# Probability tiles transposed by DMAs and 32x32 blocks instead of by TensorE, in attention followed by a mixture of experts

### Which function is being tuned?

```python
q_pool = q.reshape(B, H, S // 2, 2, D).mean(axis=3)
scores = scale * np.matmul(q_pool, k.transpose(0, 1, 3, 2))
scores = scores - np.max(scores, axis=-1, keepdims=True)
attn = np.exp(scores)
attn = attn / (np.sum(attn, axis=-1, keepdims=True) + 1e-09)
x = np.matmul(attn, v)                 # heads side by side: 4 x 576 x 512
# per token, e is the argmax of x @ w_gate, or the token before's e:
h = np.maximum(x[b, s] @ w1[e], 0.0)
out[b, s] = p[e] * (h @ w2[e])
```

### What was edited?

TensorE no longer transposes the full probability tiles. ScalarE writes each exponential sorted into four groups, by which 32 of the 128 keys of its chunk they belong to (`by_part`), two tiles to a buffer, three buffers in a ring. For each half head (two tiles) four DMAs of 288 KB take one group of 32 columns each from all 128 partitions and lay it on 32 partitions (`cross`), 2304 B a row. VectorE then transposes 32x32 blocks, 128x768 elements an instruction, six a head, straight into pT (`turn`). The weighing is in three parts, spread over the phase, and comes two heads after the scores instead of one; so there is one more phase at the end. The output copies change place: oT, the tail's pT and oT's tail go from VectorE to ScalarE. K^T is loaded to partitions 0 to 63 alone, and the rest is worked out from there into partitions 64 to 127; the host no longer doubles it. q is summed in place. V, x and the early expert weights move at other points of the SP queue. The tail tile's transposes stay on TensorE.

```diff
-LAST = HEADRUNS + 1
-OUT_AFTER = 5
-CODES_AFTER = 5
+LAST = HEADRUNS + 2
+HALVES = 2
+PER = FULL // HALVES
+SUB = 32
+PARTS = P // SUB
+THIRDS = 3
+TC = KC // THIRDS
+RING = 3
...
-    qsum = sb("qsum", [P, 2, 2, NQ])
     qstack = [sb(f"qstack{i}", [P, 2, QCOLS], F32R) for i in range(2)]
     kstack = [sb(f"kstack{i}", [P, 2, SEQ], F32R) for i in range(2)]
-    probs = [sb(f"probs{side}", [P, FULL, SEQ]) for side in range(2)]
+    probs = [sb(f"probs{n}", [P, PARTS, PER, KC, SUB]) for n in range(RING)]
+    crossed = [sb(f"crossed{half}", [P, PARTS, PER, KC, SUB]) for half in range(HALVES)]
...
-    pT = sb("pT", [P, KC, BANK])
+    pT = sb("pT", [P, THIRDS, FULL, TC, P])
...
+    def probs_of(head, half):
+        return probs[(HALVES * head + half) % RING]
+
+    def wait_probs_crossed(eng, head, half):
+        n = HALVES * head + half - RING
+        if n >= 0:
+            eng.wait_ge(crossed_in[n % HALVES], 16 * PARTS * (n // HALVES + 1))
+
+    def wait_crossed(eng, head, half):
+        eng.wait_ge(crossed_in[half], 16 * PARTS * (head + 1))
+
+    def wait_turned(eng, head, half, third):
+        eng.wait_ge(turned[half], THIRDS * head + third + 1)
...
-            sp.dma_start(kraw[:, side], k_t[p, side]).then_inc(k_loaded[side], 16)
+            sp.dma_start(kraw[0:DH, side], k_t[p, side]).then_inc(k_loaded[side], 16)
...
+        def cross(head, half):
+            for i in range(PER):
+                wait_round_used(sp, head, PER * half + i)
+            if head:
+                wait_turned(sp, head - 1, half, THIRDS - 1)
+            for to in range(PARTS):
+                sp.dma_start(crossed[half][to * SUB:(to + 1) * SUB].rearrange("b of i c a -> b of (i c a)"),
+                             probs_of(head, half)[:, to].rearrange("p i c a -> p (i c a)")).then_inc(crossed_in[half], 16)
...
-            if projected(f) and side == 0:
-                store_x(out_pair(f))
-            if side == 1 and 2 <= p < NPAIR:
-                wait_turn(sp, 2 * (p - 2) + 2, "o_tail")
-                load_v(p)
+            if side == 1 and 2 <= p - 1 < NPAIR:
+                wait_turn(sp, 2 * (p - 1), "o_tail")
+                load_v(p - 1)
+            if f == EARLY_FROM + 2:
+                early_rows_back()
+            if scored(f):
+                cross(f, 0)
+                cross(f, 1)
             if p + 1 < NPAIR:
                 sp.wait_ge(q_split, 2 * (p - 1) + side + 1)
                 load_q(p + 1, side)
                 sp.wait_ge(k_split, 2 * (p - 1) + side + 1)
                 load_k(p + 1, side)
+            if projected(f) and side == 1:
+                store_x(out_pair(f))
...
-            if f == EARLY_FROM + 8:
-                early_weights(2)
             if f == EARLY_FROM + 7:
                 early_slots()
+            for n in range(1, DC):
+                if f == EARLY_FROM + 7 + n:
+                    early_weights(n)
...
     def round_k(unit, buf, side):
-        return unit.tensor_scalar(kstack[buf][:, side], kraw[:, side], 1.0, 1.0, ALU.mult, ALU.mult)
+        return unit.tensor_scalar(kstack[buf][0:DH, side], kraw[0:DH, side], 1.0, 1.0, ALU.mult, ALU.mult)
 
     def rest_k(unit, buf, side):
-        return unit.tensor_tensor(kstack[buf][DH:P, side], kraw[DH:P, side], kstack[buf][DH:P, side].bitcast(F32), ALU.subtract)
+        return unit.tensor_tensor(kstack[buf][DH:P, side], kraw[0:DH, side], kstack[buf][0:DH, side].bitcast(F32), ALU.subtract)
...
-        def turn(f, c):
-            side = (f - 1) % 2
-            dst = bank(f, c)
-            wait_bank(pe, f, c)
-            if c == 0:
-                wait_round_used(pe, f - 1, FULL - 1)
-            for i in range(FULL):
-                last = nc.tensor.transpose(dst[:, i * P:(i + 1) * P], probs[side][:, i, c * P:(c + 1) * P], ident[:])
-            last.then_inc(turn_full, 1)
...
-        def weigh(f):
-            g = f - 1
-            p, side = g // 2, g % 2
+        def weigh(f, third):
+            head = f - 2
+            p, side = head // 2, head % 2
             v = vraw[p % 2][:, side]
-            dst = bank(f, "o")
-            wait_bank(pe, f, "o")
-            if side == 0:
-                pe.wait_ge(v_loaded[p % 2], 16 * (p // 2 + 1))
-            for c in range(KC - 1):
-                half = c % 2
-                if c == KC - 3:
-                    wait_turn_used(pe, f, KC - 3)
-                    wait_turn_used(pe, f, KC - 2)
-                nc.tensor.matmul(dst[half * DH:(half + 1) * DH, :], v[:, c, :], pT[:, c, :], start=(c < 2), stop=False)
-            wait_turn_used(pe, f, KC - 1)
+            dst = bank(f, "o").rearrange("p (i q) -> p i q", q=P)
+            if third == 0:
+                wait_bank(pe, f, "o")
+                if side == 0:
+                    pe.wait_ge(v_loaded[p % 2], 16 * (p // 2 + 1))
+            for half in range(HALVES):
+                wait_turned(pe, head, half, third)
+            for c in range(TC - 1):
+                nc.tensor.matmul(dst[c * DH:(c + 1) * DH], v[:, third * TC + c, :], pT[:, third, :, c, :], start=(third == 0), stop=False)
             for half in range(2):
-                cols = slice(half * BANK // 2, (half + 1) * BANK // 2)
-                last = nc.tensor.matmul(dst[half * DH:(half + 1) * DH, cols], v[:, KC - 1, :], pT[:, KC - 1, cols],
-                                        start=False, stop=True)
-            last.then_inc(turn_full, 1)
+                tiles = slice(half * PER, (half + 1) * PER)
+                last = nc.tensor.matmul(dst[half * DH:(half + 1) * DH, tiles], v[:, third * TC + TC - 1, :], pT[:, third, tiles, TC - 1, :],
+                                        start=False, stop=(third == THIRDS - 1))
+            last.then_inc(part_weighed if third < THIRDS - 1 else o_full, 1)
...
         for f in PHASES:
             if f < 2:
                 first_score(f)
+            elif scored(f):
+                score(f, 0)
+            if tail_weighed(f):
+                weigh_tail(f)
             if weighed(f):
-                turn(f, 0)
-            if scored(f) and f >= 2:
-                score(f, 0)
-            if weighed(f):
-                turn(f, 1)
-                turn(f, 2)
+                weigh(f, 0)
             if scored(f):
                 score(f, 1)
             if f == 0:
                 keep_warm(12)
-            if weighed(f):
-                turn(f, 3)
-                turn(f, 4)
             if scored(f):
                 score(f, 2)
             if weighed(f):
-                turn(f, 5)
+                weigh(f, 1)
             if f == LAST:
                 early_transposes(pe)
             if projected(f):
-                output(f, "out", (2, 3) if f % 2 else (0, 1))
+                output(f, "out", (0, 1) if f % 2 else (2, 3))
             if f == LAST:
                 output(f, "out_last", (0, 1))
             if scored(f):
                 score(f, 3)
-            if f == EARLY_FROM + 1:
-                turn_codes(f)
             if f == 0:
                 keep_warm(8)
             if weighed(f):
-                turn(f, 6)
-                turn(f, 7)
+                weigh(f, 2)
...
-        def save_t(f, c):
-            wait_turn(act, f, c)
-            nc.scalar.activation(pT[:, c, :], bank(f, c), ACT.Copy).then_inc(bank_free(f, c), 1)
+        def by_part(f, i, chunks):
+            return probs_of(f, i // PER)[:, :, i % PER, chunks].rearrange("p to c a -> p c to a")
 
         def take_exp(f, i):
             p, side = f // 2, f % 2
             col = 2 * i + side
             if f == 0 and i == 0:
                 act.wait_ge(rests_zeroed, 1)
+            if i % PER == 0:
+                wait_probs_crossed(act, f, i // PER)
             act.wait_ge(max_ready, QT * p + side * FULL + i + 1)
-            nc.scalar.activation(probs[side][:, i, 0:2 * THIRD].rearrange("p (a b) -> p a b", a=2), slot(f, i)[:, 0:2, 0:THIRD],
+            nc.scalar.activation(by_part(f, i, slice(0, 2 * TC)), slot(f, i)[:, 0:2, 0:THIRD],
                                  ACT.Exp, bias=negmax[:, p % 2, col:col + 1], scale=1.0,
                                  accum_out=rowsum[:, p % 2, col:col + 1]).then_inc(two_banks_free[ROUNDS[f, i] % 2], 1)
-            nc.scalar.activation(probs[side][:, i, 2 * THIRD:SEQ], slot(f, i)[:, 2, 0:THIRD],
+            nc.scalar.activation(by_part(f, i, slice(2 * TC, KC)), slot(f, i)[:, 2, 0:THIRD],
                                  ACT.Exp, bias=negmax[:, p % 2, col:col + 1], scale=1.0,
...
+        def save_o_half(f):
+            head = f - 2
+            side = head % 2
+            wait_turn(act, f, "o")
+            if head >= 2:
+                act.wait_ge(o_added, head - 1)
+            nc.scalar.activation(o_half[own_rows(side), :], bank(f, "o")[own_rows(1 - side), :], ACT.Copy).then_inc(bank_free(f, "o"), 1)
+
         def save_o(f):
-            side = (f - 1) % 2
-            wait_turn(act, f, "o")
-            if f >= 3:
```

(155 more changed lines are left out.)

62 lines of the change are left out of this document (24 added, 38 removed).

### Where does the old version spend its time?

How to read it: one execution, slowest core, us unless ns; L and a number is a source line. 1 busy time by engine, 2 the same in 40 slices (tenths; PEclk the granted TensorE clock), 3 DMA queues, 4 the chain that set the end, 5 groups by cost and what they waited for, 6 DMA issues and landing times.

```text
span 818.5 us, 14547 instructions
## 1 busy us (share of the span) xinstructions
PE 805.9 (98%) x5319; PEld 530.3 (65%) x5320; DVE 451.1 (55%) x646; ACT 439.7 (54%) x875; POOL 366.0 (45%) x357
## 2 busy tenths in 40 slices
PE   7999999999999999999999999999999999999997
PEld 6787877878878778788788777633433433433433
DVE  5786776756757757767877655622332332332332
ACT  4776765866866767767667662234324324324321
POOL 4975666657647647557558512011221221221221
PEclk9999999999999999999999999999999999999999
DMA  6543253243243242334562004977715385010010
GB/s 232 174 137 99 71 161 101 65 154 103 71 147 102 77 142 88 120 127 120 188 218 46 16 1 157 332 249 231 234 48 182 118 254 180 28 44 20 27 41 30
DMA packets 52550, 100.95 MB, mean 123 GB/s; under 512 B 25406, under 2 KB 25936, under 8 KB 52499
## 3 DMA queue, kind: packets, MB, share of 16 engines
q1 hardware_dynamic: 48643, 88.85, 33.9%
q0 software_dynamic: 3568, 10.23, 3.9%
q10 hardware_dynamic: 288, 1.18, 0.4%
HBM read 90.78 MB, written 9.99 MB: 123 GB/s over the span
## 4 chain that ended last, share of the span: by engine, by line
PE 96%; DVE 1%; ACT 1%; DMA 1%; issue 0%; POOL 0%; ACTq 0%; POOLq 0%
PE psum L596 16%; PE psum L635 15%; PE psum L1460 15%; PE psum L666 14%; PE psum L1482 14%; PE psum L623 4%; PE psum L702 2%; PE psum L650 2%; PE psum L1472 2%; PE psum L684 2%; PE psum L1395 2%; PE psum L670 2%; PE psum L1386 1%; PE psum L1448 1%; PE psum L1496 1%; DVE negmax L981 1%
## 5 line engine op out<-in xcount | busy, mean ns | idle before, releaser
L981 DVE TENSOR_REDUCE negmax<-psum 128x1 f32<-128x1152 f32 x144 | 195.4, 1358 | 64.9 <-PE psum L596 45.6
L596 PE MATMUL psum<-kstack,qstack 128*128 128x384 f32 x756 | 165.5, 354 | 0.2
L635 PE MATMUL psum<-ident,probs 128*128 128x128 f32 x1152 | 159.5, 274 | 0.7 <-ACT pT L767 0.4
L767 ACT ACTIVATE pT<-psum 128x512 f32<-128x512 f32 x192 | 114.6, 597 | 56.0 <-PE psum L635 54.1
L635 PEld LDWEIGHTS psum<-ident,probs 128*128 128x128 f32 x1152 | 134.0, 140 | 14.2 <-issue 6.2
L596 PEld LDWEIGHTS psum<-kstack,qstack 128*128 128x128 f32 x756 | 127.8, 190 | 0.9 <-ACT probs L775 0.7
L1462 PE MATMUL psum<-second,xgT 128*64 128x512 f32 x288 | 127.6, 595 | 0.0
L1460 PE MATMUL psum<-wbuf,xgT 128*64 x288 | 127.5, 595 | 0.0
L775 ACT ACTIVATE probs<-psum,negmax 128x768 f32<-128x768 f32 x128 | 115.6, 903 | 17.8 <-DVE negmax L981 17.6
L1484 PE MATMUL psum<-second,shared 128*64 128x512 f32 x272 | 119.5, 592 | 0.0
L1482 PE MATMUL psum<-wbuf,shared 128*64 x272 | 119.5, 592 | 0.0
(11 more groups left out here) (266 smaller groups left out, 1050.5 us busy)
## 6 DMA issues: line engine op xcount, KB each, us to landing
wbuf<-in_w SPq DMA_DIRECT2D x64, 512.0 KB, 4.3
qraw<-in_q_t SPq DMA_DIRECT2D x31, 576.0 KB, 3.9
kraw<-in_k_t SPq DMA_DIRECT2D x30, 576.0 KB, 3.9
vraw<-in_v_t SPq DMA_DIRECT2D x16, 576.0 KB, 4.2
x_rows<-x_out SPq DMA_DIRECT2D x32, 128.0 KB
second<-in_w SPq DMA_DIRECT2D x8, 512.0 KB, 6.1
kraw<-in_k_t ACTq DMA_DIRECT2D x2, 576.0 KB, 3.7
x_rows<-x_out SPq DMA_DIRECT2D x32, 16.0 KB
```

The source lines that it names most:

```text
L596: last = nc.tensor.matmul(dst[:, third, 0:THIRD], qstack[p % 2][:, part, tile_cols(side, i)], kstack[p % 2][:, side, third * THIRD:(third ...
L635: last = nc.tensor.transpose(dst[:, i * P:(i + 1) * P], probs[side][:, i, c * P:(c + 1) * P], ident[:])
L767: nc.scalar.activation(pT[:, c, :], bank(f, c), ACT.Copy).then_inc(bank_free(f, c), 1)
L981: nc.vector.tensor_reduce(negmax[:, p % 2, col:col + 1], slot(f, i)[:, :, 0:THIRD], AX.XY, ALU.max, negate=True).then_inc(max_ready, 1)
```

### What were the times without the change?

| | us |
|---|---|
| median of 3 runs (lowest to highest) | 819.4 (818.95 to 819.89) |
| span of the profiled execution | 818.5 |

### What was expected?

VectorE was to bound attention at 12.1 us a head, 12.8 with 0.7 us of waits for crossings added: 32 heads x 2.25 us = 72 us less, about 7 us more at the end, 819 - 65 = 754 us, between 712 and 820.

### What happened to the run time?

Slower: a run takes 46.4% more time than it did.

The changed kernel takes 1199.3 us (median of 4 runs, 1195.01 to 1201.5) against 819.17 us for the one before beside it: 1.4636 times the time, with a 95% interval of 1.4615 to 1.4657. The profiled execution has a span of 1195.2 us, 376.7 us more than the 818.5 us before.

What follows compares the result with a forecast made beforehand.

Steps and rivals of the forecast that it cites:

- TensorE is relieved of 36 transposes a head: Attention stage: transposes leaving TensorE hold 28.1% of its chain of waits, 8.5 us a pair of heads; 21.6 us stays.
- The crossing at 14 us a pair: DMA engines in attention: crossing adds 4.7 MB a pair, 14 us at 332 GB/s, about 23 us with the rest.
- The strongest way to the other side: Crossing DMAs into only 32 partitions run at half peak: 37 us a pair, 18 a head, about 900 us; slower 0.16.
- VectorE as the limit at 12.1 us a head: Attention: VectorE's maxima, output, reciprocals and 12 block transposes (0.87 us each, 10.4 in all) make 24.1 us a pair.
- Seven us more at the end: End of attention: a crossing and its transposes come before the last weighing, costing about 7 us more.

### Why was the prediction wrong?

Forecast were 754 us and a gain of 65 us; measured were 1199.3 us and a loss of 380 us. The main cause: each DMA that crosses probabilities (128 rows of 2304 B from SBUF to SBUF) lays them on 32 neighbouring partitions, and its packets take almost three times as long as those of the same DMA onto every fourth partition. With that one change attention ended at 650.0 us instead of 877.2, 227 of the 376 us lost.

The parts of the loss, by single runs in which one thing after the other was taken away (end of attention, the first matmul of the expert stage, us; another order might share them out somewhat otherwise):

| kernel | end | difference |
|---|---|---|
| changed | 877.2 | |
| crossings write every fourth partition | 650.0 | 227.2: which partitions are written |
| and x is stored ahead of the second crossing | 574.2 | 75.8: place of the store in the queue |
| no crossings at all (x stored where the change has it, five buffers in the ring) | 552.2 | 22.0: other cost of the crossings, with the store and the ring put otherwise |
| before the change | 501.5 | 50.7: VectorE as the limit, the longer end |

- **TensorE is relieved of 36 transposes a head: right, and worth little by itself.** From 20 us to the end of attention its busy share fell from 99.8% (479.0 of 480 us) to 55.5% (471.9 of 850). The forecast had no term for TensorE's clock: the mean granted clock, 1.00 before (2.4 GHz), was 0.75 after, a mixture of the levels of 2.4 and 1.2 GHz, and the same number of recorded score matmuls, 738, kept it busy 190.0 us instead of 161.0 (before, then after):

```profile
20.00:500.00 480.00, 161.03 (x738) 123.84 (x738) 1.00 0.36 110
```

```profile
20.00:870.00 850.00, 190.03 (x738) 156.01 (x737) 0.75 0.88 140
```

  That it set the end was not shown: in the run without crossings, with a clock of 0.92 from 30 to 540 us, VectorE was busy 499.8 of these 510 us, and the chain of waits from 200 to 300 us was 79% block transposes and maxima on VectorE.

- **The crossing at 14 us a pair: the step that failed.** The forecast took the peak of loads (332 GB/s) for the copies into 32 partitions. What a packet really took follows from the share of the 16 DMA engines that the queue held: 71.7% of 16 x 1195.2 us = 13,711 us in the changed kernel, 48.2% of 16 x 967.6 us = 7,462 us with every fourth partition, and 29.1% of 16 x 884.5 us = 4,118 us without crossings (packets, MB, share of 16 engines):

```profile
q1 hardware_dynamic: 83587, 155.51, 71.7%
```

```profile
q1 hardware_dynamic: 83587, 155.51, 48.2%
```

```profile
q1 hardware_dynamic: 46723, 80.00, 29.1%
```

  The crossings are 32,768 packets of 2304 B (128 a DMA, 8 DMAs a head, 32 heads). If the rest of the queue took what it took without them, they took 0.293 us each into neighbours, 126 GB/s over 16 engines, and 0.102 us into every fourth partition, 361 GB/s. The other packets took somewhat longer too, so 0.293 us is a little high: the mean over the trace's records of the 2304 B packets is 0.280 us (132 GB/s) against 0.102 us. A pair needs 2048 of them, 36 to 37.5 us of full DMA engines instead of the 14 forecast, and that alone is more than the 30.1 us that a pair took before. Everything else in the queue waited behind: the loads of q, V and K^T landed after 14.6, 18.4 and 15.5 us, against 3.9 to 4.2 before.

  Why these destinations are slow is not settled. The rows also travel differently: in the copy onto 32 neighbours most go to a partition far from their own, while with every fourth partition each row stays in its group of four, and in a copy onto all 128 (2.8 us from issue to landing, attention ended at 647.9 us) in its own partition. No run spreads the rows wide and far at once, so distance stays an untested rival to the crowding of neighbours. It isn't the number of partitions written, nor the four rows that go to one partition: with every fourth partition both are the same, and the packets are fast.

  The Trainium skill, "SBUF — State Buffer", section "Door 1: The DMA port swizzle", says that the rate of a DMA depends on how many of 16 SBUF ports its partitions reach, that partitions 0 to 31 reach only 8 of them, and it measures 189 GB/s for these against 328 GB/s for all 128 at 1 MiB. This case agrees in direction and finds a larger difference, 126 to 132 against 361 GB/s. By the formula in the Trainium skill every fourth partition touches all 16 ports, and the run that wrote those ended attention within 0.4% of the one that wrote all 128 (650.0 and 647.9 us). That fits the mapping without testing it alone, for the reason above. Why about a third of the rate is left and not half stays open.

- **The strongest way to the other side: the right place, too small and too unlikely.** The forecast also named DMAs into only 32 partitions at half the peak, 18 us a head and about 900 us in all, with 0.16 for slower. Which 32 decides, not that they are 32, and the rate into neighbours was 126 to 132 GB/s, below half of 332. Two more costs came on top, the store's place in the queue and slower block transposes. (At 18 us a head the forecast's own terms give 819 + 32 x 2.95 = 913 us.)

- **The place of the stores of x: not in the forecast.** VectorE may not overwrite x_out, the normalised output of a pair, before the last pair's is stored. The SP queue issues in order, and the store stands behind the second crossing of the phase, which itself waits for a block transpose in the next phase, and behind the loads. VectorE waited 131 us for it in the changed kernel and 89.5 us with the crossings onto every fourth partition; in that kernel, with the store ahead of the second crossing, VectorE's wait for stores was gone and attention ended 75.8 us earlier.

- **VectorE as the limit at 12.1 us a head: the right engine, mis-sized.** The block transpose of 128x768 was put at 0.87 us from copies and maxima with flat operands; it took 1.55 us. The rows used (0.681 us for 512 columns, 1.358 us for 1152) give 0.95 us on the line through them; that a read from SBUF brings it down to 0.87 us had no row behind it. With the crossings left out, and the 768 elements written side by side instead of to every fourth place as the only further change, it took 0.951 us and attention ended 71.4 us earlier (480.8 for 552.2 us): the write of every fourth element costs 0.6 us a transpose. So VectorE has 12 x 1.55 = 18.6 us of transposes a pair by these means and not 10.4 (a little less in the end, since instructions in a row overlap in the records: three took 4.37 us). The Trainium skill, "SBUF — State Buffer", in the same section on the port swizzle, says that SBUF has 16-byte lines and that an access that crosses to a new line pays: every fourth float32 is a new line each time, and the trace agrees with 1.56 against 0.95 us. With crossings taken away altogether a pair took 29.1 us between 225.9 and 255.0 us, against 30.1 before, and attention still ended 50.7 us later. VectorE was busy 499.8 of the 510 us from 30 to 540 us in that run, against 333.2 of 480 us before. So its one-time work on constants and routing, which had been hidden beside a TensorE that set the pace, had no free time left to run in: over the first ten heads (28.8 to 196.8 us) a head took 16.8 us, over the next 21 (to 521.3 us) 15.5 us. How the 50.7 us divide between this work and the longer start and end was not measured.

- **Seven us more at the end: not measured by itself.** From VectorE's last regular run of three block transposes (521.3 us) to the first expert matmul (552.2 us) the run without crossings took 30.9 us, and its chain there held 4.39 us of the gather of early tokens too. The kernel before has no block transposes to count from, so the difference stays open.

K^T loaded to 64 partitions was not tried alone; GpSimd's subtraction for it took 2.63 us in place of 2.65.

### What carries over to other kernels?

Price a DMA by where it writes as well as by its bytes: a copy that laid its rows on a block of 32 neighbouring partitions here ran at about a third of the rate of the same copy onto every fourth partition. When work moves from one engine to another, size the new instruction with its own access pattern, and add that engine's one-time work, since it is hidden no longer. On an in-order DMA queue, look for who waits for each transfer that now stands behind a new wait: the stores of 288 KB a pair cost 76 us by their place in the queue, once the crossings were fast.

### What did the runs show of the hardware?

- A DMA of 128 rows of 2304 B from SBUF to SBUF took 0.28 to 0.29 us a packet into 32 neighbouring partitions (the rows mostly going to a far partition) and 0.102 us into every fourth partition (the rows staying in their group of four); the median from issue to landing was 10.8 and 2.8 us.
- VectorE's 32x32 block transpose of 128x768 float32 took 0.951 us with a flat write and 1.56 us with a write of every fourth element; runs of 96 elements on the read side made no difference (0.950 and 0.951 us).
- The mean granted clock of TensorE in the attention stage, beside the share of the time in which it was busy: 1.00 where it was busy 99.8% (before), 0.96 with 88% (flat writes, no crossings), 0.92 with 80% (no crossings), 0.84 with 72% (every fourth partition) and 0.75 with 56% (the change). The busy shares hold the longer matmuls of the lower level too.
